# A recurrence with two expert layers on one core: key norms moved up by one to two steps, a low half and the last logits moved

**Profile.** The page is one execution under the profiler, slowest core; times in us unless marked ns, Lnnn a source line. Parts: engine busy times, 40 slices in busy tenths (PEclk is TensorE's granted clock), DMA queues, the critical chain, the costliest instruction groups (busy, mean ns, idle before and its releaser), DMA issues.

```text
span 2228.1 us, 58674 instructions
## 1 busy us (share of the span) xinstructions
PE 2129.0 (96%) x25270; PEld 1608.5 (72%) x25270; DVE 1592.3 (71%) x3313; ACT 1005.0 (45%) x1889; POOL 697.8 (31%) x636
## 2 busy tenths in 40 slices
PE   3689999999999999999999999999999999999999
PEld 3577788787778866677777766667777766667776
DVE  6877777777776457777777777777777777777666
ACT  3565665555556544333333444343334444343333
POOL 5233333323332342243332332232232232223112
PEclk9789999999999999999999999999999999999999
DMA  3211110101100100000000000000000000000000
GB/s 95 84 20 24 24 24 17 20 20 24 24 17 10 58 29 29 1 30 30 1 2 29 29 1 29 29 2 30 29 1 30 29 1 29 30 1 1 30 29 30
DMA packets 92834, 54.21 MB, mean 24 GB/s; under 512 B 75776, under 2 KB 89088, under 8 KB 92192
## 3 DMA queue, kind: packets, MB, share of 16 engines
q1 hardware_dynamic: 89712, 44.14, 7.2%
q10 hardware_dynamic: 2864, 6.30, 0.8%
HBM read 45.72 MB, written 4.72 MB: 23 GB/s over the span
## 4 chain that ended last, share of the span: by engine, by line
PE 86%; DVE 8%; POOL 3%; issue 2%; ACT 2%; DMA 0%; SPq 0%; DVEq 0%; POOLq 0%
PE pC L808 17%; PE pM L798 16%; PE pA L808 8%; PE pP L798 8%; PE pZ L798 8%; PE pM L708 7%; PE pM L722 7%; PE pX L808 4%; PE pP L530 2%; PE pC L502 2%; POOL norm L930 1%; PE pX L553 1%; PE pZ L557 1%; DVE p L1331 1%; DVE IP L1377 1%
## 5 line engine op out<-in xcount | busy, mean ns | idle before, releaser
L1017 POOL TENSOR_TENSOR mid<-s,mid 128x1024 f16<-128x1024 f32 x144 | 306.5, 2129 | 975.7 <-ACT mid L1240 975.6
L808 PE MATMUL pC<-wop,mid 128*128 128x192 f16 x4608 | 396.5, 246 | 0.0
L798 PE MATMUL pM<-x,wop 128*128 128x512 f16 x1728 | 388.6, 379 | 0.0
L808 PEld LDWEIGHTS pC<-wop,mid 128*128 128x128 f16 x4608 | 381.8, 98 | 0.0
L798 PEld LDWEIGHTS pM<-x,wop 128*128 128x128 f16 x1728 | 169.0, 98 | 203.9
L1229 ACT ACTIVATE h<-pP 128x512 f32<-128x512 f32 x96 | 57.3, 597 | 513.4 <-PE pP L798 513.4
L1240 ACT ACTIVATE mid<-s 128x1024 f16<-128x1024 f32 x192 | 203.0, 1057 | 141.3 <-DVE s L1627 139.5
L951 POOL TENSOR_TENSOR mid<-g,mid 128x256 f16<-128x256 f32 x192 | 141.5, 740 | 263.5 <-ACT mid L1127 261.9
L708 PE MATMUL pM<-x,mid 128*128 128x256 f16 x1728 | 209.7, 274 | 13.9 <-DVE g L1436 11.6
L722 PE MATMUL pM<-mid 128*128 128x256 f16 x1728 | 208.3, 278 | 0.0
L808 PE MATMUL pA<-wop,mid 128*128 128x192 f16 x2304 | 205.8, 246 | 2.0 <-DVE mid L1605 2.0
(11 more groups left out here) (227 smaller groups left out, 3613.2 us busy)
## 6 DMA issues: line engine op xcount, KB each, us to landing
stage<-in_moe_w SPq DMA_DIRECT2D x15, 1536.0 KB, 6.7
k_in<-in_k SPq DMA_DIRECT2D x24, 192.0 KB, 3.5
x<-in_q SPq DMA_DIRECT2D x24, 192.0 KB, 2.7
v_in<-in_v SPq DMA_DIRECT2D x24, 192.0 KB, 2.7
out<-mid SPq DMA_DIRECT2D x12, 384.0 KB, 2.4
x<-in_moe_w_in ACTq DMA_DIRECT2D x1, 3072.0 KB, 10.8
x<-in_moe_w_out ACTq DMA_DIRECT2D x1, 3072.0 KB, 12.7
wop<-in_moe_w SPq DMA_DIRECT2D x1, 1536.0 KB, 10.3
```

What stands on the lines that cost most here:

```text
L798: ins = pe.matmul(dst[:, :], a, b, start=kd == 0 and m_ == 0, stop=kd == KD - 1 and m_ == 2)
L808: ins = pe.matmul(bank_[:, i * DH:(i + 1) * DH], a, b, start=start and i == 0 and j == js[0] and m_ == 0, stop=stop and i == 1 and j == js ...
L1017: nc.gpsimd.tensor_tensor(aop[:, 1, S1:, j, :], s32[:, g % 2, :, :], aop[:, 0, S1:, j, :], ALU.subtract).then_inc(s_s_lo, 1)
```

**Timings so far.**

| what | value |
|---|---|
| median of 3 runs | 2228.22 us (2227.84 to 2228.54) |
| profiled execution, its own time | 2229.85 us |
| its span in the profile | 2228.1 us |
| PE busy | 2129.0 us (96%) |
| DVE busy | 1592.3 us (71%) |
| ACT busy | 1005.0 us (45%) |
| POOL busy | 697.8 us (31%) |
| granted TensorE clock, mean | 0.984 |

**Reference program.**

```python
def _attn_ref(q, k, v, beta):                  # q, k, v: (4, 8, 768, 48)
    k_n = k / (np.linalg.norm(k, axis=-1, keepdims=True) + 1e-06)
    state = zeros((B, H, D, D))
    for t in range(S):
        y[:, :, t] = q_t @ state
        state = state + beta_t * outer(k_t, v_t - state^T k_t)

def _moe_ref(x, w_in, w_out):                  # x: (3072, 384), inner width 2048
    h = x @ w_in
    return (h * sigmoid(h)) @ w_out

def _moe2_ref(x, w_gate, w1, w2):              # 8 experts, inner width 1024
    logits = x @ w_gate
    P = np.exp(logits - logits.max())
    for _ in range(8):
        P /= P.sum(1, keepdims=True) + 1e-09
        P /= P.sum(0, keepdims=True) + 1e-09
        P *= N / E
    return sum(P[:, e:e + 1] * (np.maximum(x @ w1[e], 0) @ w2[e]) for e in range(8))
```

**Modification.** The norms of the next pair move to earlier steps of the even period: squares from step 1 to 0, their sum from 2 to 1, the power and its bound on GpSimd from 3 to 2 (behind the product with beta, which is in step 2 already), the first reciprocal from 4 to 3, ahead of the masks of A, the refinement on GpSimd from 5, behind the MLP's low halves, to 4, ahead of them. The last reciprocal and the scaling of the keys move from step 0 of the odd period to the end of step 5 of the even one. The second low half of A moves from step 1 of the next period to step 5 of the same one. The last logits stand behind two tiles of the first expert's first block, and the copy and maximum of the logits behind the first group of that block on VectorE. The splitting of the first expert's weights starts one step earlier.

```diff
-            logits(NMB - 1)
             def first_product(e, n, blk):
...
                 for i, f in enumerate(TILES):
+                    if blk == 0 and i == 2:
+                        logits(NMB - 1)
...
 # GpSimd, step s of period n
+                    if n % UB == 0 and n + 2 < NU and s == 4:
+                        refine_norm(n // UB + 1)
                     mlp(part, s)
                     if x and s == 2:
                         beta_k(x)
-                    if n % UB == 0 and n + 2 < NU and s == 3:
+                    if n % UB == 0 and n + 2 < NU and s == 2:
                         root(n // UB + 1)
                         bound(n // UB + 1)
-                    if n % UB == 0 and n + 2 < NU and s == 5:
-                        refine_norm(n // UB + 1)
...
-                    if last_steps(n, s) in (5, 7, 9, 11):
+                    if last_steps(n, s) in (4, 6, 8, 10):
                         weight_sums(0, last_steps(n, s) // 2 - 2)
...
 # ScalarE
-                    if last_steps(n, s) in (3, 4):
-                        high_w1(0, last_steps(n, s) - 3)
+                    if last_steps(n, s) in (2, 3):
+                        high_w1(0, last_steps(n, s) - 2)
...
 # VectorE
             masked(first, 0)
+            low_a(first, GROUPS[1])
...
-                    if odd and s == 0:
-                        inverse_norm(n // UB + 1)
...
+                    if even and s == 0:
+                        squares(n // UB + 1)
                     if even and s == 1:
-                        squares(n // UB + 1)
-                    if even and s == 2:
                         sum_squares(n // UB + 1)
-                    if even and s == 4:
+                    if even and s == 3:
                         bound_inverse(n // UB + 1)
                     if x and s == 3:
                         mask_a(x, 0)
...
-                    if e and s == 1:
-                        low_a(e, GROUPS[1])
+                    if x and s == 5:
+                        low_a(x, GROUPS[1])
+                    if even and s == 5:
+                        inverse_norm(n // UB + 1)
...
+            def largest_logit():
+                dve.wait_ge(s_logits_done, NT)
...
                 for j in range(JQ):
                     first_halves(blk * JQ + j)
+                    if blk == 0 and j == 0:
+                        largest_logit()
```

More of the change, by code:

```diff
@@ L1212, in _ @@
                                              ).then_inc(s_gate_done, 1)
-                    if last_steps(n, s) in (3, 4):
-                        high_w1(0, last_steps(n, s) - 3)
-                    if last_steps(n, s) in (6, 8, 10, 12):
-                        high_w2(0, last_steps(n, s) // 2 - 3)
+                    if last_steps(n, s) in (2, 3):
+                        high_w1(0, last_steps(n, s) - 2)
+                    if last_steps(n, s) in (5, 7, 9, 11):
+                        high_w2(0, last_steps(n, s) // 2 - 2)
             high_outputs(part_of(PERIODS - 1), SLOTS - 1)
@@ L1484, in _ @@
                 even = n % UB == 0 and n + 2 < NU
-                odd = n % UB == 1 and n + 1 < NU
                 for s in range(SLOTS):
@@ L1545, in _ @@
                         low_part(gate_s[:, 1, :, :], gate_f[:, :, :], SWG, gate_s[:, 0, :, :]).then_inc(s_gate_done, 1)
[L1546 to L1549, removed]
+                    if last_steps(n, s) in (3, 4):
+                        low_w1(0, last_steps(n, s) - 3)
+                    if last_steps(n, s) in (5, 7, 9, 11):
+                        low_w2(0, last_steps(n, s) // 2 - 2)
             low_outputs(part_of(PERIODS - 1), SLOTS - 1)
[L1552 to L1556, removed]
-            nc.vector.memset(ones[:, :], 1.0).then_inc(s_ones, 1)
+            nc.vector.memset(ones[:, :], 1.0).then_inc(s_ones, 1)
+            def largest_logit():
+                dve.wait_ge(s_logits_done, NT)
+                nc.vector.tensor_copy(probs[:].rearrange("p t e -> p (t e)"), pL[:, 0:NT * NE]).then_inc(s_logits_out, 1)
+                dve.wait_ge(s_logits_out, 1)
+                nc.vector.tensor_reduce(lmax[:, 0:1], probs[:].rearrange("p t e -> p (t e)"), AX.X,
+                                        ALU.max).then_inc(s_lmax_part, 1)
             linked = [0]
```

**Effect.**

| | before | after |
|---|---|---|
| median of 4 runs | 2228.38 us (2227.84 to 2228.74) | 2205.18 us (2205.02 to 2205.78) |
| span of the profiled execution | 2228.1 us | 2204.1 us |
| mean granted TensorE clock of that execution | 0.984 | 0.992 (0.988 in the other three) |

The account below looks back on a forecast made before the run. In the recurrence TensorE is busiest and loses its remaining time there to the vector engine; 26.7 (keys) + 4.1 (logits) - 9 (even period) = 22 us saved, giving 2206 us, 8 in 10 between 2197 and 2218.

Parts of the forecast that it names:

- The waits for the keys go: Recurrence: scaling moved into step 5 of the even period lets TensorE find keys ready; up to 26.7 us gone, 2.43 each.
- Loss in the even period: Even period: power queued behind the beta product delays masks of A, ScalarE and g; 0.8 us per pair, 9 us net.
- Idle time of VectorE ahead of the reciprocal: Even period: vector engine done with step 3's g at 313.97, bound near 315.6; idle about 1.6 us, ahead of A's masks.
- fill idle time: Steps 5 and 6: the 2 us of scaling and low half of A would mostly fill idle time.
- The 4 us a pair that the forecast feared from the late masks: Strongest opposite case: late masks delay g and next blocks, say 4 us a pair, about 2241 us; slower overall 0.04.
- The logits' move gains 4.1 us: Last logits, behind two tiles of the first expert, no longer hold TensorE for its 4.1 us wait on x.

**Why the prediction was right, and where only its sum was right.**

The forecast was 2206 us and the time is 2205.18. The main cause of the outcome is the one named: the keys of the next pair are scaled in the even period, and TensorE no longer waits for them. With all steps of the norms put back, the kernel took 2235.15 us, so the norms are worth 30.0 us; with the scaling alone put back, it took 2232.28 us, so the scaling, given the early steps before it, carries 27.1 of them. Whether the scaling could move without the early steps was not tried. That the forecast came within 1 us was in part luck: terms that it left out or had the wrong way round nearly cancel.

- **The waits for the keys go: right.** The forecast took 36.0 us in 12 waits, less 9.3 for the start, as 26.7 us to be saved, 2.43 for each pair of units (the norms are taken once for two units). After, just the start's 9.3 us are left.
- **What a wait costs besides itself: missed.** Behind most of these waits TensorE's granted clock dropped, to a mean of 0.54 to 0.61 over some 4 us, that is, mostly to 1.2 instead of 2.4 GHz. With the scaling alone put back, a pair with the wait and no drop took 59.66 us, its neighbours with both 61.25 and 61.06: about 1.5 us a pair on top. The forecast counted waits at face value. The Trainium skill ("TensorE: Matmul & The Clock Gate", section "What's actually happening") says that the clock has two levels, set by how busy the array has lately been. The traces agree on the two levels: in the same run the first MLP's matmuls of 128x256 took 421 ns in the dip and 273 ns in the pair without one (medians). What decided that a few pairs were spared no run here shows.
- **Loss in the even period: size about right, place wrong.** The forecast took 0.8 us a pair, from the power on GpSimd coming to stand behind the product with beta. TensorE's wait for g (VectorE's product with the sigmoid in the first MLP) did grow by 0.7 us in a pair, from 1.2 to 1.9. But with the power early and the scaling back in the odd period it was 0.8: the early power does not add to it. Idle time of VectorE ahead of the reciprocal grew only from 0.89 to 1.07 us, where the forecast had 1.6. It is the scaling itself, 1.4 us with its reciprocal in step 5, that makes a second wait of 1.1 us; the forecast let it fill idle time. It delays VectorE's residual, ScalarE waits 1.13 us for that and takes the sigmoid for g behind it; with the scaling back in the odd period ScalarE has no such wait. The 4 us a pair that the forecast feared from the late masks did not come.
- **The logits' move gains 4.1 us: wrong, it loses 1.5.** With the weight splitting put back, the kernel took 2200.47 us with the logits inside the first block and 2198.98 us with them ahead of it. The wait of 4.1 us did go. But the maximum over the partitions, which holds GpSimd for about 7.5 us, came 5 us later in relation to the first expert's products: 7.3 us behind their start, where it was 2.3. The low halves of the first expert's sums queue behind it on GpSimd, VectorE waits 5.68 us for them, and TensorE as long at its first second product. The forecast followed the move on TensorE and VectorE and not on GpSimd.
- **The weight splitting one step earlier: left out, costs 4.7 us.** With it alone put back, the kernel took 2200.47 us. The part that needs GpSimd's weight sums now stands in step 5 of the last even period instead of step 6, on ScalarE and VectorE, so that it comes ahead of the g of step 6 and no longer behind it. VectorE waits 3.00 us for ScalarE, which waits for GpSimd, and TensorE waits 3.77 us, again with the clock down behind it (0.76 and 0.81 in the next two stretches of 4 us).

By the traces: 30.6 us gained up to the last keys, 5.2 lost to the end of the first MLP, 1.4 lost behind it, 24.0 in the spans. In the forecast these were 17.7 gained (26.7 less 9), nothing, and 4.1 gained. So the forecast missed 12.9 us of gain up to the last keys (eight pairs at about 1.5 us for the clock make most of it, by estimate) and 10.7 us of loss behind them; that these nearly cancel it could not know. What the low half of A is worth beside the new norms was not tried; with the old norms it is about 0.1 us a pair.

**What to carry to other kernels.**

A wait of the busiest engine is worth more than its own length where the clock drops behind it: look at the granted clock and the duration of one matmul in the stretch after the wait before pricing it. When work moves to another step, follow it in the queue of every engine that takes part, down to the small and slow pieces (a power, a maximum over partitions, a chain of three engines that splits weights): each holds whatever stands behind it in program order. A change made of several moves is best timed with each put back alone; here the norms alone account for the gain, and the kernel without the other two moves is 6 us faster still.

**What of the hardware was not expected.**

With the scaling alone put back, the same wait of 2.3 us, with the same busy time around it (1.71 of 4 us in both), was followed by a dip of the granted clock in one pair and by none in the next, in one execution.

The maximum over the partitions shows as 0.38 us on GpSimd, but the next instruction there began 7.49 us after its start (783.13 to 790.62), with 7.11 us that the profile gives to no releaser. In the kernel that instruction waits for the maximum to be done. Before, the same step took 7.6 us, and with the weight splitting put back 7.9.
